# Batch 0 of a fused attention and two MLPs: scores by two heads in one operation, fewer weight units per pair, first matmuls ahead

### What is the reference?

```python
def _attn_ref(q, k, v):                      # (4, 8, 576, 64), factor = 4
    q_d, k_d, v_d = (means of 4 rows each)   # 144 rows
    out_up = np.repeat(sm_attn(q_d, k_d, v_d), factor, axis=2)
    mask = np.abs(pos[:, None] - pos[None, :]) < factor
    scores = np.where(mask, scale * q @ k^T, -1e9)
    ...                                      # softmax, times v
    return out_up + out_local
def _moe_ref(x, w_in, w_out):                # x (2304, 512), d_ff 2048
    h = x @ w_in
    return (h * np.cos(h)) @ w_out
def _moe2_ref(x, w_gate, w_val, w_out, rms_g):   # d_ff 1536
    rms = np.sqrt(np.mean(x * x, axis=-1, keepdims=True) + 1e-06)
    xn = x / rms * rms_g
    g = xn @ w_gate
    return (g / (1 + np.exp(-g)) * (xn @ w_val)) @ w_out
```

### What does the change do?

Batch 0: the downsampled scores of both heads of a pair now come ahead of the local ones; VectorE's maxima, differences, sums and reciprocals, ScalarE's local exponential and GpSimd's normalisation each treat both heads in one operation; ScalarE makes the copies of the transposed downsampled probabilities. GpSimd does a pair's value sums one pair ahead, and two weight units after a pair in place of four. TensorE has additional bf16 matmuls on a zeroed tile (`keep_warm`), whose results nobody reads, 20 at the start and 8 and 4 in a pair. The parts for the first three input tiles of the matmuls of hidden tiles 0 to 2 are issued ahead of the last pair's transposes and values (`first_up`). The values of pair j-1 follow pair j's scores; before, those of pair j-2 did. Chunk 0: ScalarE makes all 24 remaining high parts, four a step, and GpSimd only the low parts. The loads of weight groups 1 to 5 move later: group 1 behind the loads of pair 3, groups 2 to 5 behind batch 0's values, and groups 6 and 7 go together.

```diff
 SCALE_D = SCALE / (FACTOR * FACTOR)
 NEG = -1.0e9
 U1, U2 = 2 * F1, 3 * F2
-UP = 4
+UP = 2
 U_EARLY = UP * PAIRS
+WARM = 8
 BANK = 12
 GU = 4
 SC = 3
...
                 load_groups_of_values(Wide, 0, j, s)
             if j:
                 load_values(Wide, 0, j - 1)
-                load_group(w1, j - 1, GU * (j - 1), j - 1)
+            if j == 1 or j == PAIRS - 1:
+                load_group(w1, j // 2, GU * (j // 2), j // 2)
         load_values(Wide, 0, PAIRS - 1)
-        for g in range(PAIRS - 1, 2 * BANK // GU):
+        for g in range(UP * PAIRS // GU, 2 * BANK // GU):
             load_group(w1, g, GU * g, g)
         sp.dma_start(gcol[:, :], rms_g).then_inc(g_in, 16)
...
             g.tensor_tensor(p, p, recip[0:QT, s, TP:TP + 2].unsqueeze(2).to_broadcast([QT, 2, SD]), ALU.mult).then_inc(probs_ready, 1)
             hold(pool, probs_ready, u + 1)
-        def split_unit(slot, order, hi_here=True):
-            bank, i = divmod(slot, BANK)
+        def unit_low(u):
+            bank, i = divmod(u, BANK)
             raw, hi, lo = raw_of(bank, i), part_of(bank, i, 0), part_of(bank, i, 1)
-            hold(pool, group_in[order // GU], 16)
-            if hi_here:
-                g.tensor_tensor(hi, raw, ones.to_broadcast([P, 512]), ALU.mult).then_inc(unit_hi, 1)
-            hold(pool, unit_hi, order + 1)
+            hold(pool, unit_hi, u + 1)
             g.tensor_tensor(lo, raw, hi.bitcast(F32), ALU.subtract).then_inc(unit_ready, 1)
-            hold(pool, unit_ready, order + 1)
+            hold(pool, unit_ready, u + 1)
+        def normalise_both(j):
+            hold(pool, recip_ready, 2 * j + 2)
+            p = Wide.prob[j][:, :, 0:TP, :]
+            g.tensor_tensor(p, p, recip[:, :, 0:TP].unsqueeze(3).to_broadcast([P, 2, TP, WIN]), ALU.mult).then_inc(local_probs, 2)
+            hold(pool, local_probs, 2 * j + 2)
+            p = Wide.probd[j][0:QT]
+            g.tensor_tensor(p, p, recip[0:QT, :, TP:TP + 2].unsqueeze(3).to_broadcast([QT, 2, 2, SD]), ALU.mult).then_inc(probs_ready, 2)
+            hold(pool, probs_ready, 2 * j + 2)
+        value_sums(Wide, 0, 0)
         for j in range(PAIRS):
-            value_sums(Wide, 0, j)
-            normalise(Wide, 0, j, 0)
-            normalise(Wide, 0, j, 1)
+            if j + 1 < PAIRS:
+                value_sums(Wide, 0, j + 1)
+            normalise_both(j)
             for u in range(UP * j, UP * j + UP):
-                split_unit(u, u, hi_here=False)
-        def batch(b, units=(0,) * PAIRS):
+                unit_low(u)
+        def batch(b, units=((0, 0),) * PAIRS):
             first = U_EARLY
             for j in range(PAIRS):
+                ahead, after = units[j]
                 value_sums(Narrow, b, j)
+                for u in range(first, first + ahead):
+                    unit_low(u)
                 normalise(Narrow, b, j, 0)
                 normalise(Narrow, b, j, 1)
-                for u in range(first, first + units[j]):
-                    split_unit(u, u)
-                first += units[j]
+                for u in range(first + ahead, first + ahead + after):
+                    unit_low(u)
+                first += ahead + after
             scale_y(b - 1)
         def scale_y(c):
...
                 g.tensor_tensor(y_tile(c, t), y_tile(c, t), rinv[:, t:t + 1].to_broadcast([P, 512]), ALU.mult).then_inc(y_scaled, 1)
-        batch(1, (5, 5, 5, 1))
+        batch(1, ((3, 5), (5, 5), (4, 2), (0, 0)))
         with pool.Fori(2, B) as b:
             batch(b)
         def gate_sum(f, step):
...
-        for j in range(PAIRS):
-            exps(Wide, 0, j, 0)
-            if j >= 2:
-                copy_down(Wide, 0, j - 2)
-            if j >= 1:
-                copy_pt(Wide, 0, j - 1, 0)
-            if j >= 1:
-                copy_pt(Wide, 0, j - 1, 1)
-            exps(Wide, 0, j, 1)
-            for u in range(UP * j, UP * j + UP):
-                act.wait_ge(group_in[u // GU], 16)
-                a.activation(part_of(u // BANK, u % BANK, 0), raw_of(u // BANK, u % BANK), ACT.Copy).then_inc(unit_hi, 1)
-        copy_down(Wide, 0, PAIRS - 2)
-        copy_pt(Wide, 0, PAIRS - 1, 0)
-        copy_pt(Wide, 0, PAIRS - 1, 1)
+        def exp_of_both(j):
+            act.wait_ge(diff_ready, 2 * j + 2)
+            p = Wide.prob[j][:, :, 0:TP, :]
+            a.activation(p, p, ACT.Exp, scale=SCALE).then_inc(exp_local, 2)
+        def exp_of_down_both(j):
+            act.wait_ge(dmax_ready, 2 * j + 2)
+            a.activation(dbias[0:QT], dmax[0:QT], ACT.Copy, scale=-SCALE_D).then_inc(dbias_ready, 2)
+            act.wait_ge(dbias_ready, 2 * j + 2)
+            if j >= Wide.lag:
+                act.wait_ge(pv_done, j - Wide.lag + 1)
+            for s in range(2):
+                for t in range(2):
+                    ins = a.activation(Wide.probd[j][0:QT, s, t, :], Wide.sd[s][:, t * SD:t * SD + SD], ACT.Exp,
+                                       scale=SCALE_D, bias=dbias[0:QT, s, t:t + 1],
+                                       accum_out=sums[0:QT, s, TP + t:TP + t + 1])
+                ins.then_inc(exp_down, 1)
+        def copy_both(j, s):
+            copy_pt(Wide, 0, j, s)
+            a.activation(Wide.probd[j][0:QT, s].rearrange("p a b -> p (a b)"), Wide.ptd, ACT.Copy).then_inc(ptd_copied, 1)
         def split_x(c, attention, tiles=range(KT)):
             for k in tiles:
...
                 a.activation(v, v, ACT.Sin, scale=-2.0 * math.pi, bias=consts[:, 1:2]).then_inc(cos_ready, 1)
                 if attention:
                     attend(c, f, 1)
+                if isinstance(c, int) and c == 0:
+                    for u in range(U_EARLY + 4 * f, min(U_EARLY + 4 * f + 4, U1)):
+                        unit_high(u)
                 for n in range(first + 2 * f, first + 2 * f + 2):
                     if 0 <= n < NWP and isinstance(c, int):
                         weight_high(n)
...
                 a.activation(junk, YB[t], ACT.Square, accum_out=ssq[:, t:t + 1]).then_inc(ssq_ready, 1)
             act.wait_ge(ssq_ready, TT * c + TT)
-        split_x(0, True, range(KT - 1))
+        for j in range(PAIRS):
+            exp_of_down_both(j)
+            if j >= 1:
+                copy_both(j - 1, 0)
+            exp_of_both(j)
+            if j >= 1:
+                copy_both(j - 1, 1)
+            if j == PAIRS - 1:
+                split_x(0, True, range(j - 2, j - 1))
+            if j >= 1:
+                copy_down(Wide, 0, j - 1)
+            for u in range(UP * j, UP * j + UP):
+                unit_high(u)
+            if j == 2:
+                split_x(0, True, range(j - 2, j - 1))
+        split_x(0, True, range(PAIRS - 2, PAIRS - 1))
+        copy_both(PAIRS - 1, 0)
+        copy_both(PAIRS - 1, 1)
         copy_down(Wide, 0, PAIRS - 1)
         split_x(0, True, range(KT - 1, KT))
-        with act.Fori(0, ACH) as c:
+        cosines(0, True)
+        split_x(1, True)
+        squares(0)
+        with act.Fori(1, ACH) as c:
             cosines(c, True)
             split_x(c + 1, True)
             squares(c)
...
             dve.wait_ge(pt_done, 2 * (PAIRS * b + j) + s + 1)
             v.tensor_copy(kind.probd[j][0:QT, s].rearrange("p a b -> p (a b)"), kind.ptd).then_inc(ptd_copied, 1)
-        down_qk(Wide, 0, 0)
-        for j in range(PAIRS):
-            less_max(Wide, 0, j, 0)
-            if j + 1 < PAIRS:
-                down_qk(Wide, 0, j + 1)
-            if j >= 2:
-                add_up(Wide, 0, j - 2)
-            if j >= 1:
-                copy_ptd(Wide, 0, j - 1, 0)
-            sum_up(Wide, 0, j, 0)
-            less_max(Wide, 0, j, 1)
-            if j >= 1:
-                copy_ptd(Wide, 0, j - 1, 1)
-            sum_up(Wide, 0, j, 1)
-        add_up(Wide, 0, PAIRS - 2)
-        copy_ptd(Wide, 0, PAIRS - 1, 0)
-        copy_ptd(Wide, 0, PAIRS - 1, 1)
+        def less_max_both(j):
+            dve.wait_ge(down_scores, 2 * j + 2)
+            v.tensor_reduce(dmax[0:QT, :, :], ps[0:QT, 2:4, 0:2 * SD].rearrange("p s (t k) -> p s t k", k=SD), axis=AX.X, op=ALU.max).then_inc(dmax_ready, 2)
+            sl = ps[:, 0:2, 0:TP * WIN].rearrange("p s (t k) -> p s t k", k=WIN)
+            prob = Wide.prob[j]
+            dve.wait_ge(local_scores, 2 * j + 2)
+            v.tensor_reduce(lmax[:, :, :], sl, axis=AX.X, op=ALU.max).then_inc(lmax_ready, 2)
+            if j >= Wide.lag:
+                dve.wait_ge(pv_done, j - Wide.lag + 1)
+            v.memset(prob[:, :, TP, :], 0.0)
+            dve.wait_ge(lmax_ready, 2 * j + 2)
+            v.tensor_tensor(prob[:, :, 0:TP, :], sl, lmax[:, :, :].unsqueeze(3).to_broadcast([P, 2, TP, WIN]), ALU.subtract).then_inc(diff_ready, 2)
+        def sum_up_both(j):
+            dve.wait_ge(exp_local, 2 * j + 2)
+            v.tensor_reduce(sums[:, :, 0:TP], Wide.prob[j][:, :, 0:TP, :], axis=AX.X, op=ALU.add).then_inc(sums_ready, 2)
+            dve.wait_ge(sums_ready, 4 * j + 2)
+            dve.wait_ge(exp_down, 2 * j + 2)
```

(110 more changed lines are left out.)

### What did one profiled run look like?

How to read it: one execution, slowest core, us unless ns; L and a number is a source line. 1 busy time by engine, 2 the same in 40 slices (tenths; PEclk the granted TensorE clock), 3 DMA queues, 4 the chain that set the end, 5 groups by cost and what they waited for, 6 DMA issues and landing times.

```text
span 968.3 us, 17365 instructions
## 1 busy us (share of the span) xinstructions
PE 945.9 (98%) x6016; PEld 841.7 (87%) x6016; DVE 588.6 (61%) x1193; ACT 421.2 (44%) x945; POOL 311.8 (32%) x366
## 2 busy tenths in 40 slices
PE   7889999999999999999999999999999999999998
PEld 5678888888888899999999999899888999999997
DVE  6678877766877675665768444446644456543344
ACT  4445546545644553544544433335322234433232
POOL 5948864221422175476574131112100002000000
PEclk9999999999999999999999999999999999999999
DMA  9522111111122134345346665555575555575631
GB/s 311 204 97 95 58 53 54 54 54 54 53 63 68 44 132 149 131 178 195 129 156 227 239 186 153 152 159 160 150 217 148 149 162 161 154 231 160 163 98 66
DMA packets 66172, 132.36 MB, mean 137 GB/s; under 512 B 7088, under 2 KB 7216, under 8 KB 66096
## 3 DMA queue, kind: packets, MB, share of 16 engines
q1 hardware_dynamic: 66096, 131.33, 43.1%
HBM read 104.56 MB, written 26.74 MB: 136 GB/s over the span
## 4 chain that ended last, share of the span: by engine, by line
PE 89%; DVE 3%; POOL 3%; ACT 2%; issue 1%; DMA 0%; POOLq 0%; DVEq 0%; SPq 0%; ACTq 0%
PE ps L1269 28%; PE ps L1271 27%; PE ps L1270 27%; POOL W L519 2%; PE ps L1188 1%; PE ps L1205 1%; PE ps L1343 1%; PE ps L1246 1%; PE ps L1222 1%; PE ps L1238 1%; PE ps L1225 1%; ACT L626 1%; DVE xs L967 0%; POOL vg_more L493 0%; ACT probd L626 0%
## 5 line engine op out<-in xcount | busy, mean ns | idle before, releaser
L1269 PE MATMUL ps<-xo,wu 128*128 128x384 f32 x504 | 168.6, 334 | 1.5 <-DVE gate_a L1093 1.5
L1270 PE MATMUL ps<-xo,wu 128*128 128x384 f32 x504 | 169.8, 337 | 0.0
L1271 PE MATMUL ps<-xo,wu 128*128 128x384 f32 x504 | 169.3, 336 | 0.0
L1269 PE MATMUL ps<-xs,W 128*128 128x384 f32 x384 | 133.6, 348 | 1.3 <-DVE xs L967 1.3
L1271 PE MATMUL ps<-xs,W 128*128 128x384 f32 x384 | 129.7, 338 | 0.0
L1270 PE MATMUL ps<-xs,W 128*128 128x384 f32 x384 | 129.2, 336 | 0.0
L1269 PE MATMUL ps<-W,ring 128*128 128x512 f32 x288 | 116.3, 404 | 0.0
L1271 PE MATMUL ps<-W,ring 128*128 128x512 f32 x288 | 113.4, 394 | 0.0
L1270 PE MATMUL ps<-W,ring 128*128 128x512 f32 x288 | 113.1, 393 | 0.0
L1269 PEld LDWEIGHTS ps<-xo,wu 128*128 128x128 f32 x504 | 94.6, 188 | 8.3 <-DVE gate_a L1093 1.8
L1270 PEld LDWEIGHTS ps<-xo,wu 128*128 128x128 f32 x504 | 94.5, 188 | 6.7
(11 more groups left out here) (132 smaller groups left out, 1712.6 us busy)
## 6 DMA issues: line engine op xcount, KB each, us to landing
wu<-wsplit SPq DMA_DIRECT2D x252, 256.0 KB, 2.9
wsplit<-wp SPq DMA_DIRECT2D x84, 256.0 KB, 2.0
W_raw<-w SPq DMA_DIRECT2D x8, 1024.0 KB, 13.9
qk<-qk SPq DMA_DIRECT2D x14, 576.0 KB, 4.0
gv<-wgv SPq DMA_DIRECT2D x12, 512.0 KB, 3.6
vw<-vwin SPq DMA_DIRECT2D x14, 384.0 KB, 3.1
out<-XY SPq DMA_DIRECT2D x18, 256.0 KB, 3.6
vg<-vgrp SPq DMA_DIRECT2D x26, 144.0 KB
```

Of the source, the lines that this page charges most:

```text
L1269: t_.matmul(dst, a_lo, b_hi, start=first, stop=False, skip_group_check=True)
L1270: t_.matmul(dst, a_hi, b_lo, start=False, stop=False, skip_group_check=True)
L1271: return t_.matmul(dst, a_hi, b_hi, start=False, stop=last, skip_group_check=True)
```

### What were the times without the change?

| what | before |
|---|---|
| time, median of 3 runs | 970.52 us (970.13 to 970.77) |
| time of the profiled execution | 970.04 us |
| its span | 968.3 us |
| PE busy | 945.9 us (98%) |
| DVE busy | 588.6 us (61%) |
| ACT busy | 421.2 us (44%) |
| POOL busy | 311.8 us (32%) |
| DMA read / written | 104.56 MB / 26.74 MB |
| granted TensorE clock | 1.0 |

### Did it help?

Run time went up by 0.95%.

The kernel after takes 979.75 us (median of 4 runs, 979.58 to 979.91), the one before 970.61 us beside it: a ratio of 1.0095 (1.0077 to 1.0112), slower by 9.1 us where I had forecast 9.2 us faster. The profiled execution has a span of 977.9 us against 968.3 us. TensorE's busy time rose from 945.9 to 954.2 us, and GpSimd's fell from 311.8 to 293.9 us: the work that was to leave GpSimd did leave it.

The account below looks back on a forecast made before the run. TensorE, busy 98% of the span, was taken as the bound, so time could come only from its start, before the last input tile's matmuls at 58.47 us: 7.6 + 1.5 + 3.1 - 3 = 9.2 us, giving 961 us, range 956.5 to 967.5 us.

Parts of the forecast that it names:

- Two units a pair take 7.6 us out of the path: Batch 0: six GpSimd low-part operations of 1.26 us each leave the path between the four normalisations, gaining 7.6 us.
- this needs TensorE to keep up: Batch 0: condition that added matmuls raise TensorE's half pace; if only in part, the gain shrinks to some 5 us.
- 1.5 us of VectorE's splits stood alone: Ahead of chunk 0: three 4.15 us VectorE splits fall mostly under the last normalisation, gaining an estimated 1.5 us.
- The added matmuls would have to raise the pace: Batch 0: 44 added matmuls beside the first 20 must lift TensorE's half pace; if wholly, pairs run at GpSimd's pace.
- the strongest way to a slower end: Batch 0: pace stays low, added matmuls cost some 8 us and TensorE sets the pace: 973 us; chance of slower 0.06.
- 18 matmuls ahead are 3.1 us: Ahead of chunk 0: of 27 matmuls issued ahead nine were early already; the other 18 at 0.17 us gain 3.1 us.
- The start of chunk 0 gives 3 us back: Chunk 0: TensorE has less to do during the first cosines, ScalarE four more copies a step; a loss of 3 us.

### Why was the prediction wrong?

**The main cause.** In batch 0 TensorE runs at half its pace and has some 10.6 us of work in a pair of heads, where GpSimd sets 11.1 us: a second limit stood 0.5 us behind the one that the chain of waits named. The change relieved GpSimd, and to TensorE it brought waits and more matmuls at half pace, so that a pair took 12.0 to 13.1 us in place of 11.1 us. I had forecast that chunk 0's matmuls on the last input tile would begin 9.1 us earlier (7.6 and 1.5 us). They begin 5.9 us later, and the kernel takes 979.75 us in place of 970.61 us. What shows the limit is the move of weight units alone, with and without matmuls added only to lift the pace:

| kernel | four units a pair | two units a pair |
|---|---|---|
| order of the kernel before | 970.6 us | 969.0 us |
| same, with 172 added matmuls that lift the pace | 970.4 us | 966.1 us |

Each part alone gives 0.1 or 1.6 us, both 4.5 us. In the traces the last tile's matmuls begin at 58.5 us before, at 54.1 us with two units a pair, and at 49.1 us with the added matmuls as well (a trace of 963.65 us, one of its fast executions): 4.4 us earlier at half pace, 9.4 us at full pace. And the change itself, with three times its added matmuls, took 969.4 us: 10.3 us faster than as it was made, with the full pace from 16.5 us on.

**Where the 9.6 us between the two traces lie.** The last tile's matmuls begin 5.9 us later, of which the 18 matmuls already done make good 3.1 us. The half clock at the start of chunk 0 costs about 3.8 us up to 75 us, and waits beside the moved weight work another 2.7 us up to 113 us; 0.3 us is spread behind that. By parts of the change, as far as runs separate them: the move of weight units gains 1.6 us, the added matmuls cost 3.2 us, the matmuls issued ahead give nothing. That leaves 7.4 us for the new order of heads and the operations on two heads, by difference only; no run has them alone.

**"Two units a pair take 7.6 us out of the path."** This is the step that failed. I read the chain of waits, found six operations of 1.26 us on GpSimd in it, and took their whole sum. A chain names the last releaser; it does not say how far behind the next one is. With the weight units alone the chain ran through TensorE without a gap from 5.66 to 40.7 us, and the last tile came 4.4 us earlier, not 7.6 us and more: 1.3 us from the pairs, the rest from the last pair, behind which TensorE has no more scores to do. Twenty score matmuls in 1.33 us against 0.80 us later, with the order of a pair, were enough to add up TensorE's work and find the 10.6 us. I put it down as a condition, "this needs TensorE to keep up", and did not compute it.

**"1.5 us of VectorE's splits stood alone."** This held. From the end of the last values to the last tile's first matmul it took 4.1 us before and 2.8 us after, 1.3 us less.

**"The added matmuls would have to raise the pace."** They did not: 8 and 4 a pair ran at 0.2 us each, raised it for less than 4 us around 34 us, and cost 3.2 us in all (976.5 us without them). I named this as the strongest way to a slower end, with 973 us and a chance of 0.06. The mechanism was right and the price short by 6.8 us: I had not seen the next two points.

**The order of a pair, which I had not priced.** Both heads' transposes now follow each other with nothing to cover ScalarE's copies. Without the added matmuls TensorE waits twice for 1 us in each pair, and a pair takes 11.8 us although its work shrank. The scores that now come first wait for VectorE's sums of q and k: TensorE begins its first pair at 7.09 us, not at 5.22 us, and waits 1.57 us for them again at the second. Putting the transposes between the scores again moved the wait to VectorE (1.87 us a pair, 978.8 us), since the operation on both heads' maxima waits for the second head and holds back the sums for the next pair.

**"18 matmuls ahead are 3.1 us."** With all of them back in chunk 0 the time was 979.69 us, the same. The 3.1 us are there, but the matmuls done early leave TensorE with a wait of 2.81 us ahead of the last tile, and the clock halves behind it. Without them there is no such wait, and the first scores of chunk 0 take 0.80 us in place of 1.33 us.

**"The start of chunk 0 gives 3 us back."** For the moved weight units this was the right size: alone they lost 2.9 us in chunk 0, at either pace. A part is ScalarE's four copies a step, 2.09 us in front of each step's cosines: in the version with the most added matmuls, eight of the 24 moved to GpSimd gave 1.5 us (966.9 to 965.4 us). Spreading the copies thinner did the reverse: 982.5 us at two a step, where GpSimd's fixed order waited for them (in its trace 1.7 of the 3.3 us stood ahead of chunk 0 and had another cause), and 982.2 us at three, where the clock fell twice more. What I had not seen is the half clock. Filling the wait in front of it kept the clock up but gave only 0.4 us (979.4 us), since waits for ScalarE and VectorE came out in its place.

### What carries over to other kernels?

Before a chain of waits is turned into a gain, add up each other engine's work in the same period at the pace of that stage: the gain ends at the next one, here after 0.5 us of some 2.5 us a pair. Matmuls added for the clock can cost their time at half pace and bring nothing (8 and 4 a pair: 3.2 us lost) or pay several times over (24 and 12: 10.3 us better), so try two or three counts, and only where TensorE's pace is what limits (on the kernel before 172 of them gave 0.1 us). Work issued ahead leaves a gap where it stood; if the clock falls in the gap, the loss can eat the gain (3.1 against 3.8 us here). Taking two heads in one operation makes the first head wait for the second; look at who needed the first result early.

### What did the runs show of the hardware?

TensorE can have work without a gap and stay at the lower level: with the weight units alone it was the whole chain from 5.66 to 40.7 us, and its score matmuls took 1.26 us (20 of 64x64) all that time; in the kernel with three times the added matmuls the pace was full behind the first pair's 24. So a busy share near 100% says nothing of the pace; the length of one operation, beside the same operation elsewhere, does. Two levels show plainly in the 384-column matmuls, issued every 0.32 us at the lower and 0.174 us at the higher. The Trainium skill, "TensorE: Matmul & The Clock Gate", section "Back-to-back issue gap", has the same: columns over 1.2 GHz, or over 2.4 GHz and 2.5 ns, that is 320 and 162.5 ns as an estimate; the trace agrees to the nanosecond at the lower level and within 12 ns at the higher.

The wait of 2.81 us ahead of the last tile stands in six of the ten kernels with the new order of heads, and in all six the first scores of chunk 0 took 1.33 us. In the four that lack it, three with 22 matmuls in it and one with the early matmuls undone, they took 0.80 us. The same page, section "Why this matters for your kernels", asks for no idle gaps of TensorE between bursts of matmuls if the pace is to hold, and here the runs agree. Of shorter waits they do not say which ones the level survives: the level fell behind waits of 1.06 and 1.39 us with three copies a step, and stayed at full behind 1.12 and 1.42 us with two. A wait of 1.5 us ahead of the same scores left it at full with the 22 matmuls alone (at 72.99 us) and was followed by the lower level with the pairs filled too (at 61.11 us, granted 0.59 from 62 to 64 us). Why, and why a stage without any gap stayed at the lower level, is not isolated by any run here.

Score matmuls of two heads, on rows 0 to 63 and 64 to 127, overlap when they are neighbours: eight in a row (64x144) took 1.25 us, four alone 1.23 us, both at the lower level. The Trainium skill, same page, "Part 3: Packing small matmuls — row/col tiling", says that tiles of the array can work at once; the trace agrees. It is what the new order truly saves TensorE, some 1.2 us a pair, and the waits took it back.
